# Attention with two MoE layers in one kernel: table copies moved to ScalarE, and the first expert's weight chunks loaded and split at other steps

### What does this kernel compute?

```
for t in range(S):                                  # B,H,S,D = 4,8,768,48
    cur = einsum('bhd,bhe->bhde', u[None] * kt, vt)
    y[:, :, t] = einsum('bhd,bhde->bhe', rt, state + cur)
    state = w[None, :, :, None] * state + einsum('bhd,bhe->bhde', kt, vt)
x = y as (3072 tokens, 384)
e_idx = argmax(x @ w_gate)                          # 8 experts
gate_w = softmax(x @ w_gate)[e_idx];  eom = sigmoid(x @ w_output_gate)
out[mask] = gate_w * eom[:, e] * (relu(x[mask] @ w1[e]) @ w2[e])     # w1: 384x1024, w2: 1024x384
out = (silu(out @ w_gate2) * (out @ w_val)) @ w_out # d_ff = 1536
```

### What does the change do?

The four small copies that put routing tables into place (seen, and three into PSUM) go from VectorE to ScalarE, behind a new semaphore on which VectorE waits before its first search and TensorE before its first state product. The first zeroing of k_pad covers only the padding columns, and TensorE's warm-up waits for the identity alone. Loads of the eight chunks of expert 0 are spread over steps up to 11, their w_hi over steps 2 to 17; w_lo of chunks 0 to 3 is made in steps 3, 5, 7 and 9, that of chunks 4 to 7 behind the last row store. The first zero fill is two halves in steps 5 and 6. One row's scaling moves from step 23 to step 22.

```diff
-        HI_AT = (1, 2, 3, 4, 5, 6, 7, 8)
-        LO_AT = (2, 3, 4, 5, 6, 7, 8, 9)
-        FILL_AT = 6
+        LOAD_AT = (0, 0, 2, 4, 8, 9, 10, 11)
+        HI_AT = (2, 4, 6, 8, 11, 13, 15, 17)
+        LO_AT = (3, 5, 7, 9)
+        FILL_AT = (5, 6)
...
-                step = shares + 1 + (b if shares + n < STEPS else b // 2)
+                step = min(shares + 1 + b, STEPS - 2) if shares + n < STEPS else shares + 1 + b // 2
...
+            def fill_first(half):
+                sp.dma_start(x_sorted[half * W // 2:(half + 1) * W // 2, :].rearrange("(t p) n -> p t n", p=WP),
+                             zeros[0:WP, :].unsqueeze(1).to_broadcast([WP, WT // 2, ROW])).then_inc(first_filled, 16)
...
                 load_qkv(0, b)
-                load_chunk(0, b - 2)
+            load_chunk(0, 0)
...
-                    if i + 2 >= RAW and i + 2 < FC1:
-                        sp.wait_ge(w_split, i + 3 - RAW)
-                    if i + 2 < FC1:
-                        load_chunk(0, i + 2)
-                    if i == FILL_AT:
+                    for f in range(1, FC1):
+                        if i == LOAD_AT[f]:
+                            wait(sp, w_split, f + 1 - RAW)
+                            load_chunk(0, f)
+                    if i in FILL_AT:
                         sp.wait_ge(zeros_made, 1)
-                        fill(0)
+                        fill_first(FILL_AT.index(i))
...
-                turned_due, put_due, filled_due = sp.to_reg(KC * j), sp.to_reg(16 * j), sp.to_reg(16 * j + 16)
+                turned_due, put_due, filled_due = sp.to_reg(KC * j), sp.to_reg(16 * j), sp.to_reg(16 * j)
...
-            pool.memset(k_pad[:], 0.0).then_inc(pads_clear, 1)
+            pool.memset(k_pad[:, :, :, D:HALF], 0.0).then_inc(pads_clear, 1)
...
                 if i == min(STORE_AFTER):
-                    pool.wait_ge(filled, 16)
+                    pool.wait_ge(first_filled, 16 * len(FILL_AT))
                 for n in STORE_AFTER.get(i, ()):
                     store_rows(n)
+            for f in range(len(LO_AT), FC1):
+                lo_chunk(0, f)
...
+            consts_due.append(steps[0])
...
-            dve.wait_ge(tables_cast, 4)
-            done(dve.tensor_copy(seen[0:1, :], region_f[0:1, :]))
-            done(dve.tensor_copy(rank_p, rank_w[:]))
-            done(dve.tensor_copy(keep_p, flat(keep_by[B][:])))
-            settle()
-            done(dve.tensor_copy(seen_p, seen[:]))
-            settle()
...
+                        if g == 0:
+                            dve.wait_ge(tables_put, 4)
...
             turn_copies(0)
+            act_e.wait_ge(tables_cast, 4)
+            act_e.wait_ge(clears_made, 4)
+            act_e.wait_ge(route_step, consts_due[0])
+            act_e.copy(seen[0:1, :], region_f[0:1, :]).then_inc(tables_put, 1)
+            act_e.copy(rank_p, rank_w[:]).then_inc(tables_put, 1)
+            act_e.copy(keep_p, flat(keep_by[B][:])).then_inc(tables_put, 1)
+            act_e.wait_ge(tables_put, 3)
+            act_e.copy(seen_p, seen[:]).then_inc(tables_put, 1)
...
+            for n in SCALE_IN[STEPS]:
+                scale_rows(n)
             logits_copy(STEPS - 2)
-            late = SCALE_IN[STEPS]
-            scale_rows(late[0])
             x_steps(STEPS - 1)
-            scale_rows(late[1])
...
-            pe.wait_ge(setup_step, 2)
+            pe.wait_ge(setup_step, 1)
...
+                    pe.wait_ge(tables_put, 4)
```

More of the change, by code:

```diff
@@ L286, in build @@
         tables_cast = sem("tables_cast")
+        tables_put = sem("tables_put")
+        first_filled = sem("first_filled")
         turned = sem("turned")
@@ L477, in wait_slice_used @@
                 eng.wait_ge(out1_tiles, BT * (s // SLICES + 1))
-        HI_AT = (1, 2, 3, 4, 5, 6, 7, 8)
-        LO_AT = (2, 3, 4, 5, 6, 7, 8, 9)
-        FILL_AT = 6
+        LOAD_AT = (0, 0, 2, 4, 8, 9, 10, 11)
+        HI_AT = (2, 4, 6, 8, 11, 13, 15, 17)
+        LO_AT = (3, 5, 7, 9)
+        FILL_AT = (5, 6)
+        consts_due = []
         ROUTE_AT = ((5, 6, 7, 8), (9, 10, 11, 12), (13, 14, 15, 16), (17, 18, 19, 19), (21, 21, 22, 22))
```

### Where does the old version spend its time?

The page is one execution under the profiler, slowest core; times in us unless marked ns, Lnnn a source line. Parts: engine busy times, 40 slices in busy tenths (PEclk is TensorE's granted clock), DMA queues, the critical chain, the costliest instruction groups (busy, mean ns, idle before and its releaser), DMA issues.

```text
span 816.7 us, 18466 instructions
## 1 busy us (share of the span) xinstructions
PE 796.0 (97%) x6780; PEld 720.3 (88%) x6780; DVE 462.5 (57%) x803; ACT 361.8 (44%) x718; POOL 508.9 (62%) x460
## 2 busy tenths in 40 slices
PE   7999998989999999999999999999999999999996
PEld 6888887989999999999888889988888998888896
DVE  8878887422222222245777768277767827776730
ACT  3544554234434443346444445354444535444431
POOL 6987776045555545564766654888665488866554
PEclk9999998999999999999999999999999999999999
DMA  8987662647546655542122211322221132221111
GB/s 172 213 196 159 149 149 89 175 127 179 140 131 183 164 137 151 147 121 35 59 64 75 67 59 59 125 79 91 72 60 59 59 126 85 91 67 59 59 40 67
DMA packets 166383, 88.61 MB, mean 108 GB/s; under 512 B 87589, under 2 KB 164005, under 8 KB 166309
## 3 DMA queue, kind: packets, MB, share of 16 engines
q1 hardware_dynamic: 163016, 77.83, 36.9%
q0 software_dynamic: 3072, 9.45, 3.1%
q10 hardware_dynamic: 221, 0.32, 0.1%
HBM read 72.99 MB, written 14.59 MB: 107 GB/s over the span
## 4 chain that ended last, share of the span: by engine, by line
PE 91%; DVE 2%; DMA 2%; issue 2%; SPq 1%; POOL 1%; ACT 0%; POOLq 0%
PE bank L1524 9%; PE bank L1526 9%; PE bank L1525 9%; PE y_banks L1582 5%; PE y_banks L1584 5%; PE y_banks L1583 5%; PE s_banks L1524 4%; PE s_banks L1525 4%; PE s_banks L1526 4%; PE bank L1582 4%; PE bank L1583 4%; PE bank L1584 4%; PE y_banks L1500 3%; PE s_banks L1461 3%; PE s_banks L1582 2%; PE s_banks L1584 2%
## 5 line engine op out<-in xcount | busy, mean ns | idle before, releaser
L665 POOL TENSOR_TENSOR w_lo<-raw,w_hi 128x768 fp32r<-128x768 f32 x64 | 118.1, 1846 | 117.5 <-ACT w_hi L1174 117.5
L1051 DVE SCALAR_TENSOR_TENSOR h_lo<-bank,h_hi 128x416 fp32r<-128x416 f32 x64 | 37.9, 592 | 142.9 <-ACT h_hi L1244 142.9
L748 POOL TENSOR_TENSOR wg_lo<-comb,wg_hi 128x512 fp32r<-128x512 f32 x36 | 50.5, 1402 | 79.4 <-ACT wg_hi L1266 79.4
L1244 ACT ACTIVATE h_hi<-bank 128x416 fp32r<-128x416 f32 x64 | 33.1, 518 | 130.6 <-PE bank L1526 130.6
L1524 PE MATMUL bank<-xT_hi,w_hi 128*128 (+1 forms) x192 | 68.0, 354 | 0.0
L1526 PE MATMUL bank<-xT_hi,w_lo 128*128 (+1 forms) x192 | 67.9, 354 | 0.0
L1525 PE MATMUL bank<-xT_lo,w_hi 128*128 (+1 forms) x192 | 67.6, 352 | 0.0
L1582 PE MATMUL y_banks<-xc,wg_hi 128*128 128x512 f32 x168 | 66.2, 394 | 0.1
L1584 PE MATMUL y_banks<-xc,wg_lo 128*128 128x512 f32 x168 | 66.0, 393 | 0.0
L1583 PE MATMUL y_banks<-xc,wg_hi 128*128 128x512 f32 x168 | 65.9, 393 | 0.0
L753 POOL TENSOR_TENSOR wg_lo<-raw_f,wg_hi 128x1152 fp32r<-128x1152 f32 x12 | 32.6, 2714 | 49.2 <-ACT wg_hi L1271 49.2
(11 more groups left out here) (260 smaller groups left out, 2296.7 us busy)
## 6 DMA issues: line engine op xcount, KB each, us to landing
raw<-in_moe_w_dram SPq DMA_DIRECT2D x128, 192.0 KB, 3.1
raw_f<-in_moe_w_val_dram SPq DMA_DIRECT2D x36, 192.0 KB, 2.6
raw_f<-in_moe_w_gate_dram SPq DMA_DIRECT2D x36, 192.0 KB, 2.8
raw_f<-in_moe_w_out_dram SPq DMA_DIRECT2D x36, 192.0 KB, 3.1
raw_f<-in_moe_w_out_dram SPq DMA_DIRECT2D x12, 576.0 KB, 4.0
x_sorted<-zeros SPq DMA_DIRECT2D x8, 625.6 KB
k_in<-in_k_dram SPq DMA_DIRECT2D x24, 192.0 KB, 3.3
r_in<-in_r_dram SPq DMA_DIRECT2D x24, 192.0 KB, 3.2
```

The lines of the kernel that those rows point to most:

```text
L665: pool.tensor_tensor(w_lo[:, f, :], raw[:, f % RAW, 0:WC], w_hi[:, f, :].bitcast(F32), ALU.subtract).then_inc(w_split, 1)
L748: pool.tensor_tensor(wg_lo[s % 2][:, GATES * P:WG], flat(comb[:]), wg_hi[s % 2][:, GATES * P:WG].bitcast(F32), ALU.subtract).then_inc(f_lo ...
L1051: dve.scalar_tensor_tensor(h_lo[:, f % 4, :], bank[f % 2][:, 0:W], 0.0, h_hi[:, f % 4, :].bitcast(F32), ALU.max, ALU.subtract).then_inc(h_ ...
```

### How fast was the old version?

| | before |
|---|---|
| median of 3 runs | 817.83 us (815.36 to 819.26) |
| the profiled execution: its own time / span | 818.56 us / 816.7 us |
| busy in the span: PE, DVE, ACT, POOL | 97%, 57%, 44%, 62% |
| attention begins its first mask (L875) | at 11.42 us |
| first matmul of the experts (L1524) | at 152.68 us |
| DMA share from 24 to 60 us | 0.94 to 0.96 |
| granted TensorE clock 140 to 160 us, 170 to 180 us | 0.88, 0.90 |
| chain of waits: PE share of the span | 91% |

### Did it help?

The edit cost 0.81% of the run time.

The changed kernel takes 825.38 us (median of 12 runs, 821.24 to 830.61) against 818.64 us of the kernel before (median of 12, 815.36 to 823.01): 1.0081 times the time, 95% interval 1.0054 to 1.0107. It is slower by 6.7 us. The profiled execution of the changed kernel took 821.24 us (span 819.4 us) and was the fastest of its twelve, so its trace shows less loss than the median.

What follows compares the result with a forecast made beforehand. The chain of waits was taken to run on TensorE almost alone from 12 to 132 us and again from 168 us. Terms: 817.8 - 0.6 - 0.5 + 2.5 = 819.2 us; predicted 819 us, range 815 to 822.

Steps and rivals of the forecast that it cites:

- the beginning: Before the first mask: copies on ScalarE and the shorter memset start that mask about 0.5 us sooner or more: -0.6 us.
- the middle of attention: TensorE's own work: fewer w_lo give little, but the one pause of 0.91 us may shrink with spread loads: -0.5 us.
- the passage to the experts: Behind GpSimd's last store: four late w_lo delay the tables to 152.9 us and SyncE's window 1 work: +2.5 us.
- VectorE gets in between two w_lo: Table sums behind the last store: three end at 146.2, 148.1 and 149.9 us, tables made at 152.9 us.
- SyncE's chain: Window 1: start moves from 150.69 to about 153.3 us; the delay arrives whole through the 7.18 us row load: +2.5 us.
- the strongest way to end slower: Passage to the experts: TensorE's longer pause keeps its clock low longer, about 823 us; slower by over 0.5% had chance 0.13.

Runs made afterwards that it cites:

- the beginning alone: Changed kernel with loads, w_hi, w_lo and zero fill of before; copies on ScalarE, short memset, early warm-up and earlier row scaling stay: 819.36 us, ratio 1.0016.

### Why was the prediction wrong?

The main cause of the slowdown: four w_lo (GpSimd's remainders of weight chunks, each made from two SBUF tiles, 1.78 us each, back to back) behind the last row store kept a VectorE product of two SBUF inputs waiting until the last of them was done, 7.59 us for work of 0.27 us. The tables of windows were made 7.36 us later, SyncE started the work for the experts' second window 5.22 us later, and TensorE turned (transposed) its rows 4.45 us later. With the four w_lo made to wait for the tables, and all else of the change kept, the kernel took 819.6 us against 825.4 us; the kernel before took 818.5 us beside it (ratio 1.0008, interval 0.9981 to 1.0035). With the four w_lo alone moved behind the last row store in the kernel before, it took 827.7 us against 818.5 us.

The prediction added up -0.6 us for the beginning, -0.5 us for the middle of attention and +2.5 us for the passage to the experts. The term that was mis-sized most is the last: the order of the w_lo and the tables was worth 5.8 us, not 2.5. The rest of the change was put at -1.1 us and came out at +1.1 us, an amount that the interval does not tell from nothing.

- **The step that failed: that VectorE gets in between two w_lo.** The collision itself was forecast: the prediction said that the tables would collide with the late w_lo, and that the delay would reach the end through SyncE's chain. It assumed that VectorE gets in between two w_lo, so that three sums of tables cost one w_lo each and the tables are made at 152.9 us. VectorE got in nowhere: one product waited through all four, and the rest of the table work followed behind it (155.08 us). SyncE's start moved by 5.2 us instead of the 2.6 us that were worked out: 2.2 us of the difference are the later tables, and 0.4 us that SyncE started 0.83 us behind them and not 0.4 us. The assumption came from a copy that ended together with one GpSimd product, and behind that product GpSimd's next one started only after a short gap (9.99 + 1.00 us, then 11.07 us); four w_lo with nothing to wait for took 7.12 us from the first start to the last end, less than four times their mean of 1.85 us. That the gap decides it is argued from these rows; no run varied it.
- The Trainium skill, in "SBUF — State Buffer", section "Who interferes with whom", says that VectorE with two SBUF inputs contends with a GpSimd instruction that reads SBUF, and calls the ports that the two share "an exclusive lock". By that rule the trace agrees on who waits: the product of two SBUF tiles took 7.59 us beside w_lo, while in the kernel with w_lo behind the tables a VectorE subtraction with one input in PSUM kept its 0.59 us beside them. The Trainium skill, in the section "SBUF: two separate sides" of the same page, has the lock held for one whole instruction; the measured wait went through four, and the measurement decides.
- **The beginning: -0.6 us was forecast, none arrived.** The first mask moved by -1.25 us, twice as much as forecast: the scores for it were ready at 10.10 us, and the prediction had left them at 10.95 us. But the sixth mask was only 0.40 us earlier (34.54 against 34.94 us), with the waits for landing q, k and v grown: GpSimd's scaling of k waited 4.9 us for v's transfers in the first 60 us, against 0.4 us before. With the beginning alone changed these waits were 2.1 us, and the kernel took 819.4 us, ratio 1.0016 (0.9989 to 1.0044). What failed here was to carry a gain at the start through to the end; the steps behind it waited for transfers instead. That these waits took the lead is argued from them; no run removed them.
- **The middle: -0.5 us was forecast, the sign was wrong.** The small pauses on TensorE did go (1.06 us of idle time from 48 to 60 us before, none after, and the mask at step 10 started 2.46 us earlier than before), but then GpSimd stood 3.95 us ahead of its first row store instead of 1.82 us, TensorE went idle and its granted clock fell to 0.71 between 64 and 68 us. The next mask was 0.88 us later than before. The pause was 4.2 to 5.7 us in the other kernels with late w_lo, and 1.45 us where eight w_lo stood in the first steps. In each kernel with the long pause, one transfer of the second instruction queue (q14) falls into it, and in the two with the short one none does. A fetch of instructions may be behind it; that is an inference from six traces, and its cause stays open. So does its share of the 6.7 us: the pause was 4.22 us in the kernel whose w_lo waited for the tables, which lost nothing measurable in the median, but the kernel with only the w_lo moved, with 5.69 us, was the slowest.
- **The clock.** The prediction named longer pauses with a low clock behind them as the strongest way to end slower, at 823 us. They came, in one of two forms, each seen in one execution of its kernel. In the changed kernel a new pause of 2.85 us at the first expert matmul was followed by half clock until 162 us, which filled the wait for the second window. In the kernel with only the w_lo moved, and in the changed kernel with four loads a step later, the pause there was 2.60 and 2.96 us, the clock stayed full, TensorE waited 4.07 and 4.17 us at the second window, and the half clock came there. The profiled execution of the changed kernel had the first form and took 821.2 us, the fastest of twelve, with a mean clock of 0.990; the slowest took 830.6 us at 0.981. That a trace of this kernel shows only 2.7 us of the loss is the luck of that execution.

From the first rows turned to the second window's rows turned took 16.7 us before, 16.2 us with the beginning alone, 16.2 us with the w_lo behind the tables, and 20.8, 21.4 and 21.0 us in the three kernels whose w_lo stood ahead of them. That is 4 to 5 us of the 5.8 us between the two orders; the rest is within the spread of the runs.

The profiled executions also split the whole span. From the start of the last mask of attention to the end:

| | last mask starts | from there to the end |
|---|---|---|
| the kernel before | 131.5 us | 685.2 us |
| the beginning alone | 132.0 us | 683.7 us |
| all of the change, w_lo behind the tables | 136.7 us | 685.0 us |
| all of the change | 132.6 us | 686.7 us |
| all of the change, four loads a step later | 136.4 us | 692.3 us |
| the kernel before, four w_lo moved | 135.3 us | 690.5 us |

With w_lo behind the tables nothing is lost behind attention, though this was the slowest of ten executions. With w_lo ahead of them 1.6 to 7.1 us are lost there. Attention itself ended 1.1 to 5.2 us late in the four kernels with the long pause. In the two where it ended latest, 2.0 and 2.6 us of that were already there at the third mask, ahead of any pause at the store: GpSimd had waited 2.3 and 2.6 us for a v to land, against 0.8 us in the changed kernel, whose steps up to there are the same. So part of what attention costs differs from one execution to the next, and six traces can't size it.

### What carries over to other kernels?

Before work is moved into a gap of one engine, look at what the engine next to it does in that gap, and at the kind of its operands: a chain of tiny VectorE operations on two SBUF tiles can be stopped by a train of GpSimd operations for the whole train, not for one of them, as it was in all three kernels here that were built so. The cure cost nothing that could be measured here, where the moved work is due later: one wait on a semaphore, which puts the w_lo behind the tables, gave back 5.8 us. The averages showed no trace of it (1.85 us for a w_lo and 57% for VectorE, before and after); look for the one instruction with a long span beside its twins.

### What was not expected of the hardware?

- A VectorE operation on two SBUF inputs waited through four consecutive GpSimd instructions, in three kernels: 7.59 and 7.82 us for a product that takes 0.27 us, and 7.78 us for a difference of 7 columns that takes 0.15 us.
- The wait lies inside the recorded span of VectorE's operation, and that span begins 0.33 to 0.63 us ahead of the first w_lo's, while the last row store still ran. The recorded starts don't tell which of the two waits; the common end does.
- GpSimd's first indirect store was preceded by 3.95 to 5.69 us of idle time (3.4 to 3.7 us of it a silent stretch of its queue) in the four kernels with four w_lo in the steps before, and by 1.45 and 1.82 us of idle time in the two with eight.
- A low clock can hide in a wait: the half clock from 156 to 162 us cost the profiled execution of the changed kernel little, because TensorE would else have waited for the second window's rows (0.99 us of idle time were left there, where two kernels with a full clock waited 4.07 and 4.17 us).
